# Three slots of a routed layer give only their logits; their outputs are computed in the next stage's search

## The diff under test

In slots 2, 4 and 6 the output products have only the 8 logit columns. The relu output of these slots, their gate and a copy of their expert's w2 (loaded by SyncE in slots 5, 7 and 9) are kept in tiles of the second stage. The 24 missing products of 384 columns stand between TensorE's steps of the first search, in place of ten of the keep_busy products; ScalarE scales and stores their results, and the first gather of rows waits for that. In these slots VectorE evacuates the next slot's transposed rows ahead of the gate's steps, and ScalarE asks for the rows after them one slot sooner. Slots up to 6 are written out (up to 10 on SyncE). On TensorE and VectorE the loop over the slots that always exist has no condition, and the rest stand in nested conditions.

```diff
@@ -65,6 +65,8 @@
+LATE = 2, 4, 6
+LATE_LOADS = 5, 7, 9
@@ first_layer: the loops @@
-    def loop(eng, body):
-
-        for i in range(AHEAD + 1):
+
+    def loop(eng, body, written=LATE[-1] + 1):
+
+        for i in range(written):
             body(i, i % 2, i // 2)
...
+    def loop_nested(eng, body, written=LATE[-1] + 1):
+
+        for i in range(written):
+            body(i, i % 2, i // 2)
+        eng.wait_ge(s_plan, SLOT_STEPS)
+        used = eng.value_load(last_slot[0:1, E - 1:E], min_val=NT, max_val=SLOTS + AHEAD)
+        turn = written // 2
+        sure = (NT - written + 1) // 2
+        with eng.Fori(0, sure) as j:
+            body(2 * j + written, 1, j + turn)
+            body(2 * j + written + 1, 0, j + turn + 1)
+
+        def rest(j):
+            if j < (SLOTS + AHEAD - written) // 2:
+                with eng.If(used > 2 * j + written):
+                    body(2 * j + written, 1, j + turn)
+                    body(2 * j + written + 1, 0, j + turn + 1)
+                    rest(j + 1)
+        rest(sure)
+        return eng.snap((used // 2) * 2)
...
@@ first_layer, on_sync @@
+            if isinstance(i, int) and i in LATE_LOADS:
+                k = LATE_LOADS.index(i)
+                expert = sp.value_load(slot_expert[0:1, LATE[k]:LATE[k] + 1], min_val=0, max_val=E - 1)
+                sp.dma_start(w2d[:, k, :, :], io["w2"][bass.ds(expert, 1), :, :].rearrange(
+                    "o (m p) n -> p (o m) n", p=P)).then_inc(s_w2d, 16)
-        last = loop(sp, body)
+        last = loop(sp, body, LATE_LOADS[-1] + 2)
...
@@ first_layer, on_scalar @@
-            if not is_slot(i, 0):
+            if not is_slot(i, 0) and late(i) is None:
                 load_x(i + 1, 1 - q, turn if q == 0 else turn + 1)
...
-                act.activation(hid_t[:, half * g:half * (g + 1), :], p_h[g][:, :, :], ACT.Relu).then_inc(s_relu, 1)
+                hid = hid_t if late(i) is None else hid_d[:, late(i), :, :]
+                act.activation(hid[:, half * g:half * (g + 1), :], p_h[g][:, :, :], ACT.Relu).then_inc(s_relu, 1)
...
+            if isinstance(i, int) and late(i + 1) is not None:
+                load_x(i + 2, q, turn + 1)
             act.wait_ge(s_y, i + 1 + CREDIT)
+            if late(i) is not None:
+                act.sem_inc(s_out[q], 16)
+                return
             act.dma_start(io["y_rows"][bass.ds(place(i, shifted) * P, P), :], y_row[:, q, :]).then_inc(s_out[q], 16)
...
@@ first_layer, on_vector @@
+            if late(i) is not None:
+                x_evac(i + 1, 1 - q)
             gate(i, q)
-            if not is_slot(i, 0):
+            if not is_slot(i, 0) and late(i) is None:
                 x_evac(i + 1, 1 - q)
             dve.wait_ge(s_o, i + 1 + CREDIT)
             logits_out(i, q)
+            if late(i) is not None:
+                dve.tensor_copy(gate_d[:, late(i):late(i) + 1], col[:, q, 12:13]).then_inc(s_y, 1)
+                return
...
-        last = loop(dve, body)
+        last = loop_nested(dve, body)
...
@@ first_layer, on_tensor @@
-                ins = pe.matmul(p_o[:, :], hid_t[:, m, :],
-                                w2s[:, bass.ds(half, 1), m, :].rearrange("p o n -> p (o n)"),
-                                start=(m == 0), stop=(m == KF - 1))
+                if late(i) is None:
+                    ins = pe.matmul(p_o[:, :], hid_t[:, m, :],
+                                    w2s[:, bass.ds(half, 1), m, :].rearrange("p o n -> p (o n)"),
+                                    start=(m == 0), stop=(m == KF - 1))
+                else:
+                    ins = pe.matmul(p_o[:, HD:HD + E], hid_d[:, late(i), m, :],
+                                    w2s[:, bass.ds(half, 1), m, HD:HD + E].rearrange("p o n -> p (o n)"),
+                                    start=(m == 0), stop=(m == KF - 1))
             ins.then_inc(s_o, 1)
-        loop(pe, body)
+        loop_nested(pe, body)
...
@@ second_layer @@
+    hid_d = keep["hid_d"] = sb("hid_d", [P, len(LATE), KF, P], F32)
+    w2d = keep["w2d"] = sb("w2d", [P, len(LATE), KF, HD], F32)
+    gate_d = keep["gate_d"] = sb("gate_d", [P, len(LATE)], F32)
...
         pool.wait_ge(keep["s_rows"], 1)
+        pool.wait_ge(keep["s_late_out"], 16 * len(LATE))
         get(0)
...
+        def late_out(k):
+
+            act.wait_ge(s_late, k + 1)
+            act.activation(o_row[:, 0, k, :], p_o[k % 2][:, :], ACT.Copy, scale=gate_d[:, k:k + 1]).then_inc(s_late_ev, 1)
+            act.wait_ge(s_late_ev, k + 1)
+            act.dma_start(io["y_rows"][bass.ds((LATE[k] - shifted) * P, P), :], o_row[:, 0, k, :]
+                          ).then_inc(keep["s_late_out"], 16)
...
+        def late_y(at):
+
+            for f in at:
+                k, m = f // KF, f % KF
+                if f == 0:
+                    pe.wait_ge(keep["s_w2d"], 16 * len(LATE))
+                if m == 0 and k >= 2:
+                    pe.wait_ge(s_late_ev, k - 1)
+                ins = pe.matmul(p_o[k % 2][:, :], hid_d[:, k, m, :], w2d[:, k, m, :], start=(m == 0),
+                                stop=(m == KF - 1))
+                if m == KF - 1:
+                    ins.then_inc(s_late, 1)
+
+        late_y(range(0, 3))
         pe.wait_ge(s_v, HIGH)
         pe.transpose(p_m[0:1, :], high[:, :], ident[:, :]).then_inc(s_bound, 1)
+        late_y(range(3, 4))
         pe.wait_ge(s_v, BOUND)
         pe.matmul(p_m[:, 0:1], ones[0:1, :], bound[0:1, :], start=True, stop=True).then_inc(s_bound, 1)
+        late_y(range(4, 6))
         for k in range(len(FAR)):
             count(0, k)
             digit(0, k)
+            late_y(range(6 + 2 * k, min(8 + 2 * k, 13)))
         total(0)
+        late_y(range(13, 16))
         rank(0)
-        keep_busy(pe, 10, p_h[2][:, 0:P], ident)
+        late_y(range(16, 24))
         tables(0, 5)
         keep_busy(pe, 15, p_h[2][:, 0:P], ident)
```

More of the change, by code:

```diff
@@ L1276, in first_layer @@
     x_in, x_t, hid_t, shift, s_plan = (keep[n] for n in ("x_in", "x_t", "hid_t", "shift", "s_plan"))
+    hid_d, w2d, gate_d, s_w2d = (keep[n] for n in ("hid_d", "w2d", "gate_d", "s_w2d"))
     y_row, w2g, col, lg, ex, square = (keep[n] for n in ("y_row", "w2g", "col", "lg", "ex", "square"))
@@ L1287, in first_layer @@
     SCALE, GATE = 9, 13
-    PAIRS = (SLOTS + AHEAD - 3) // 2
-    def loop(eng, body):
-        for i in range(AHEAD + 1):
+    def loop(eng, body, written=LATE[-1] + 1):
+        for i in range(written):
             body(i, i % 2, i // 2)
@@ L1295, in loop @@
         used = eng.value_load(last_slot[0:1, E - 1:E], min_val=NT, max_val=SLOTS + AHEAD)
[L1296 to L1300, removed]
+        turn = written // 2
+        with eng.Fori(0, (SLOTS + AHEAD - written) // 2) as j:
+            with eng.If(used > 2 * j + written):
[7 more added lines that the diff above has]
+        used = eng.value_load(last_slot[0:1, E - 1:E], min_val=NT, max_val=SLOTS + AHEAD)
+        turn = written // 2
+        sure = (NT - written + 1) // 2
[4 more added lines that the diff above has]
+            if j < (SLOTS + AHEAD - written) // 2:
+                with eng.If(used > 2 * j + written):
+                    body(2 * j + written, 1, j + turn)
+                    body(2 * j + written + 1, 0, j + turn + 1)
+                    rest(j + 1)
+        rest(sure)
         return eng.snap((used // 2) * 2)
@@ L1309, in is_slot, with late @@
         return isinstance(i, int) and i == n
+    def late(i):
+        return LATE.index(i) if isinstance(i, int) and i in LATE else None
     def on_sync(sp):
@@ L1636, in second_layer @@
     s_verdict = sem("b_verdict", False)
+    s_late = sem("b_late", False)
+    s_late_ev = sem("b_late_ev", False)
     def rows_out(eng):
@@ L1713, in o_evac @@
             act.activation(o_row[:, p % 2, i, :], p_o[(TE * p + i) % 2][:, :], ACT.Copy).then_inc(s_oev, 1)
+        def late_out(k):
[4 more added lines that the diff above has]
+                          ).then_inc(keep["s_late_out"], 16)
+        shifted = act.value_load(keep["shift"][0:1, 0:1], min_val=0, max_val=AHEAD)
+        for k in range(len(LATE)):
+            late_out(k)
         for i in range(TE):
@@ L2450, in program @@
                 "s_slot": [sem(f"s_slot{i}", False) for i in range(2)], "s_wg": sem("s_wg", False), "s_rows": sem("s_rows", False),
-                "s_ends_known": sem("s_ends_known", False), "s_redo": sem("s_redo", False)}
+                "s_ends_known": sem("s_ends_known", False), "s_redo": sem("s_redo", False),
+                "s_w2d": sem("s_w2d", False), "s_late_out": sem("s_late_out", False)}
         def stage(f, *more):
@@ L2467, in program @@
         attend = stage(attention, general(attention_any, route_any))
+        second = stage(second_layer, general(assign_any) + general(second_any))
         first = stage(first_layer)
-        second = stage(second_layer, general(assign_any) + general(second_any))
         with nc.Block(no_gpsimd_drain=True) as block:
```

## What the kernel has to compute

```python
def _moe_ref(x, expert_emb, tau, w1, w2):
    ...
    expert_idx = np.argmax(logits, axis=1)
    ...
    for e in range(E):
        mask = expert_idx == e
        ...
        h = np.maximum(x[mask] @ w1[e], 0.0)
        out[mask] = gate_w[mask, None] * (h @ w2[e])

def _moe2_ref(x, w_gate, w1, w2):
    ...
    logits = x @ w_gate
    order = np.argsort(-logits.flatten())
    for idx in order:
        tok, e = (int(idx) // E, int(idx) % E)
        if assigned[tok] >= 0 or counts[e] >= cap:
            continue
        assigned[tok] = e
        counts[e] += 1
    ...
    for e in range(E):
        mask = assigned == e
        h = np.maximum(x[mask] @ w1[e], 0.0)
        out[mask] = h @ w2[e]
```

## Where the time went without the edit

| what | us |
|---|---|
| median of 3 runs | 801.56 (799.66 to 803.03) |
| the profiled execution | 800.12, span 798.1 |
| TensorE busy | 765.8 (96%) |
| VectorE busy | 433.6 (54%) |
| ScalarE busy | 321.8 (40%) |
| first layer, from its first output product to the last slot's logits | 174.8 to 472.3 |
| first search, up to the first gather of rows | 474.98 to 504.12 |

### Its profile

The page is one execution under the profiler, slowest core; times in us unless marked ns, Lnnn a source line. Parts: engine busy times, 40 slices in busy tenths (PEclk is TensorE's granted clock), DMA queues, the critical chain, the costliest instruction groups (busy, mean ns, idle before and its releaser), DMA issues.

```text
span 798.1 us, 17197 instructions
## 1 busy us (share of the span) xinstructions
PE 765.8 (96%) x5988; PEld 563.2 (71%) x5989; DVE 433.6 (54%) x1161; ACT 321.8 (40%) x815; POOL 141.3 (18%) x152
## 2 busy tenths in 40 slices
PE   8999999997999999999999975999999999999998
PEld 7878888786788777788777854855666565656654
DVE  8999999854233332323332347676757686674000
ACT  5879788844443444433444420112121212112120
POOL 5131444240000000000000000103222131402201
PEclk9999999999999999999999995999999999999999
DMA  8989899546657575657575420441515051527100
GB/s 280 328 277 384 316 381 326 203 154 230 228 178 258 190 270 192 199 202 272 188 266 185 157 84 17 173 158 60 179 41 197 21 197 47 182 104 275 48 21 32
DMA packets 68848, 149.61 MB, mean 187 GB/s; under 512 B 4968, under 2 KB 37104, under 8 KB 68784
## 3 DMA queue, kind: packets, MB, share of 16 engines
q1 hardware_dynamic: 53952, 114.03, 40.6%
q0 software_dynamic: 6912, 23.75, 8.7%
q10 hardware_dynamic: 7920, 10.99, 4.3%
HBM read 130.06 MB, written 18.69 MB: 186 GB/s over the span
## 4 chain that ended last, share of the span: by engine, by line
PE 70%; DVE 4%; issue 2%; DMA 2%; ACTq 1%; POOL 0%; ACT 0%; DVEq 0%; POOLq 0%
PE p_o L1508 17%; PE p_h L1497 16%; PE p_gh L1981 15%; PE p_go L2011 15%; PE p_search L1934 2%; DVE reach L1769 1%; PE p_turn L1475 1%; PE p_gx L1968 1%; PE p_gh L1995 1%; DMA x_in<-sorted_rows 1%; PE p_rows L1960 1%; DMA sorted_rows<-rows,pos 1%; DVE row_is L1832 1%; PE p_search L1946 0%; DMA out<-o_row,table 0%
## 5 line engine op out<-in xcount | busy, mean ns | idle before, releaser
L1508 PE MATMUL p_o<-w2s,hid_t 128*128 (+1 forms) x432 | 152.6, 497 | 2.9 <-ACT hid_t L1379 2.9
L1497 PEld LDWEIGHTS p_h<-x_t,w1s 128*128 128x128 f32 x1248 | 143.4, 192 | 7.2
L1497 PE MATMUL p_h<-x_t,w1s 128*128 128x128 f32 x1248 | 143.5, 275 | 0.0
L2011 PE MATMUL p_go<-w2s,g_hid 128*128 128x384 f32 x384 | 131.4, 489 | 0.0
L1981 PE MATMUL p_gh<-g_t,w1s 128*128 128x384 f32 x366 | 126.4, 494 | 0.0
L1508 PEld LDWEIGHTS p_o<-w2s,hid_t 128*128 128x128 f32 x432 | 78.8, 192 | 49.2 <-issue 4.5
L2011 PEld LDWEIGHTS p_go<-w2s,g_hid 128*128 128x128 f32 x384 | 70.4, 190 | 42.4
L1981 PEld LDWEIGHTS p_gh<-g_t,w1s 128*128 128x128 f32 x366 | 66.7, 190 | 43.8 <-issue 6.1
L1379 ACT ACTIVATE hid_t<-p_h 128x512 f32<-128x512 f32 x52 | 31.0, 597 | 153.0 <-PE p_h L1497 135.4
L1720 ACT ACTIVATE g_hid<-p_gh 128x384 f32<-128x384 f32 x64 | 31.4, 491 | 110.2 <-PE p_gh L1981 106.3
L1433 DVE TENSOR_SCALAR col<-col 128x1 f32<-128x1 f32 x27 | 4.2, 154 | 130.5 <-ACT ex L1383 130.5
(11 more groups left out here) (274 smaller groups left out, 1020.5 us busy)
## 6 DMA issues: line engine op xcount, KB each, us to landing
w1s<-in_w SPq DMA_DIRECT2D x28, 1536.0 KB, 6.5
kr_t<-in_kr_t SPq DMA_DIRECT2D x24, 512.0 KB, 5.6
w2t<-in_w_t SPq DMA_DIRECT2D x16, 768.0 KB
w1s<-in_w1b SPq DMA_DIRECT2D x8, 1536.0 KB, 6.5
w2s<-in_w2b SPq DMA_DIRECT2D x8, 1536.0 KB, 10.1
w2s<-in_w POOLq DMA_DIRECT2D x12, 768.0 KB, 7.3
w_pad<-in_w_t SPq DMA_DIRECT2D x24, 256.0 KB, 7.9
v_pad<-in_v_pad SPq DMA_DIRECT2D x24, 256.0 KB, 9.1
```

The lines of the kernel that those rows point to most:

```text
L1497: ins = pe.matmul(p_h[g][:, m, :], w1s[:, q, a, f:f + P], x_t[:, q, a, :], start=(a == 0), stop=(a == KD - 1))
L1508: ins = pe.matmul(p_o[:, :], hid_t[:, m, :], w2s[:, bass.ds(half, 1), m, :].rearrange("p o n -> p (o n)"), start=(m == 0), stop=(m == KF - 1))
L2011: ins = pe.matmul(p_o[n % 2][:, :], hid[:, m, i * P:(i + 1) * P], w2s[:, p % 2, m, 0:HD], start=(m == 0), stop=(m == KF - 1))
```

## Forecast, written ahead of the run

TensorE was taken to bound the first layer. Shorter output -11.3 us, close fits +0.9, late rows +1.5, nested conditions -1, search even: about -10 us, so 791.5 us, range 787.5 to 797.

## Measured

New time over old: 0.9893, so faster.

The changed kernel takes 792.85 us (median of six executions), the kernel before 802.17 us in the same runs. The ratio is 0.9893, 95% interval 0.9876 to 0.991, so about 8.6 us faster; the medians lie 9.3 us apart. One execution of the changed kernel took 1283.8 us at a mean granted clock of 0.556 and counts in the median but not in the ratio, which compares fast executions with fast ones. The forecast was 791.5 us in a range of 787.5 to 797. The profiled execution took 792.33 us, span 790.6 against 798.1.

A forecast was written before the change was run, and what follows sets the result against it.

The forecast's parts named there:

- The price of a short product: First layer, TensorE: an 8-column output product costs as much as a 128-column one, 5.52 / 48 = 0.115 us.
- the allowance of 0.3 us: Per changed slot: 0.3 us because the next rows' relu, transposes and copy fit the shorter output closely.
- The waits from the w2 copies: Slots 5 to 10: rows come late because the three copies add 4.7 MB beside w1, about 1.5 us lost.
- 11.3 - 0.9 - 1.5: First-layer slots: 11.3 us saved by shorter output, less 0.9 us for close fits and 1.5 us for late rows.
- The search was even: First search: 16.8 us of moved work fits TensorE's waits; full clock shortens counts, some pieces delay steps by tenths; net zero.
- the strongest way to the other side: First search: clock stays at 1.2 GHz, moved work takes 33.6 us, overruns by some 12 us, ending at 804; held unlikely.
- The nested loop ends: Between VectorE's last slot and the search: nested conditions may take about 1 us off the 1.86 us.
- the main term: Slots 2, 4 and 6: output takes 1.8 us instead of 5.6, 3.8 us less each, 11.3 us for three.

## Afterwards

### Why the prediction was right

**The main cause is the shorter output of slots 2, 4 and 6.** With all 392 columns computed there again, and everything else as changed, the kernel took 801.21 us, ratio 0.9992 (0.9971 to 1.0013) to the kernel before; the changed kernel's is 0.9893 (0.9876 to 0.991). About 8 of the 8.6 us hang on these columns (0.0099 of 802 us).

**The price of a short product was right.** An output product of 8 columns has the same weights to load as one of 128. I priced an 8-column instruction like a 128-column one, 0.115 us; it took 0.96 / 8 = 0.12 us, and slots 2 and 4 became 3.5 us shorter each, as forecast with the allowance of 0.3 us. The Trainium skill, page "TensorE: Matmul & The Clock Gate", section "LDWEIGHTS (loading the stationary operand)", gives the weight load a time by its columns alone, which makes about 107 ns for 128 as an estimate. The trace's 0.12 us lies about 12% above it.

**The waits from the w2 copies were there, of the size forecast.** SyncE loads a copy of w2 for each of the three shortened slots, and I allowed 1.5 us for rows that come late behind them in slots 5 to 10. In slot 5 TensorE waited 0.82 us for rows and the slot took 1.1 us longer than before. With the copies six slots later that wait went, and 1.15 us more was spent between slot 8 and the search. The Trainium skill, page "DMA: Bandwidth & Descriptors", section "Queues, rings and completion order", says that a DMA engine takes the queues it has work for in turn; that fits rows that landed in 6.2 us with the copy under way and in 3.7 us with it moved away.

**A term of the sum was missing in slots 6 and 7.** I let slot 6 give 3.5 us as well and nothing be lost behind it. It gave 2.3, because TensorE's loop is now entered behind an output of 1.9 us, too short to cover the entry: 1.13 us idle. Then the clock fell and slot 7's hidden products took 1.55 us more. So the sum had put at nothing what the long output of slot 6 had covered, about 2.7 us. With TensorE's slots written out two further, gap and low clock there were gone, and yet the kernel took 793.54 us (ratio 0.9896): TensorE then waited 1.99 us for the rows of slot 8, which came late behind a w2 copy, and the clock fell after that wait. Only with the copies moved away too did slot 7 run free, and the search started at 463.89 instead of 466.30. The slots gave 7.1 us where I had summed 11.3 - 0.9 - 1.5 = 8.9. The loop entry and the copy stood behind each other, and removing one alone brought nothing. (The copies cost 0.4 us less in slot 5 than allowed, and slot 3 gave 0.4 us that I had not counted.) With both removed the kernel took 792.65 us (ratio 0.9875, 0.9843 to 0.9907), which is not clear of noise either; there the profile lost its gain again in the search.

**The search was even, as forecast.** It took 29.48 us to its first gather against 29.14, with the clock at full. Leaving out 21 of the 24 moved products gave 794.7 us (ratio 0.991, 0.9883 to 0.9937), no gain; but without them the search ran at half clock, so this shows that the work and the higher clock that it brings balance, and not that the work alone costs nothing. What I gave as the strongest way to the other side, a clock of 1.2 GHz throughout the search that costs 12 us, did not come in any profile, but a part of it did. In two of the six profiles of kernels with the moved products (the one with the copies later and TensorE's slots written out further, and the one with the plain loops) the clock fell to half for some 10 us of the search, which then took 31.6 and 31.4 us. From VectorE's first `reach` (the comparison that TensorE's first count waits for) to the gather these two took 27.7 and 27.5 us, the other four 24.9 to 25.0, so such a fall costs about 2.6 us and not 12: the clock comes back after some 10 us, and in that time only two groups of four moved instructions run slow throughout (2.93 us instead of 1.56). What decides whether it falls is open.

**The nested loop ends were sized half right.** With the slots at the loop's end in nested conditions, VectorE's 1.86 us before the search went entirely, where I had said about 1 us. But TensorE stopped for 0.97 us after its first four moved instructions, and VectorE's first `reach` came 0.6 us later. That leaves 1.3 us by the traces. The stop is not there with plain loops, but it is not there either with nested conditions and TensorE's slots written out two further, so nesting alone is not its cause, which stays open. With plain loops the kernel took 792.73 us (ratio 0.9891, 0.9871 to 0.9911), so the times neither show nor exclude the 1.3 us.

**The total came out close because the main term was right and the missing ones are small beside it, with some luck.** The slots gave 1.8 us less than summed, and the loop ends gave 0.9 us more in the profile, which hid half of that. After the gather the changed kernel's profile lost another 0.8 us, most of it where TensorE waits for gathered rows beside w1 and w2 loads. By the profiles the gain is 7.5 us against about 10 forecast, by the ratio 8.6 us. That landing time varies between profiles without a cause that I could find: TensorE did not wait in the profile before nor in the one with plain loops, and waited 0.4 to 1.6 us in the six others.

### What to carry to other kernels

Work of the engine that sets the pace can be moved into a stretch where it waits for another one, even between short dependent steps, if each piece is no longer than the wait it fills; here some 17 us of it cost 0.3 us net, the higher clock included. Check the length of the pieces at the low clock too: at 2.93 us a piece no longer fitted, and the steps behind it came late. Then look at what the long work had covered: loop entries, late loads and row transfers behind the shortened stage, which here took back about 3.8 us where 1.5 was forecast. Such covers lie in layers, so one of them removed alone may show nothing; read in the trace what the engine waits for next.

### What the runs showed of the hardware

- Entering a loop cost TensorE 1.12 to 1.35 us of idle time in four profiles where an output of 1.9 us stood in front of it, and nothing that shows in the four where an output of 5.6 us did.
- In slots 3 to 8, where TensorE is otherwise always busy, the clock fell to 1.2 GHz after single waits of 1.12 (in two kernels), 1.13 and 1.99 us and cost 1.55 to 1.7 us each time. It did not fall after waits of up to 0.9 us, nor after two of 1.35 and 1.46 us.
- Asked beside a w1 load and a w2 copy, 198 KB of rows landed in 5.4 to 6.9 us, each in slots 4 to 7; in slots 1 to 8 of the kernel before the median was 2.8 us. Without a copy, but beside GpSimd's loads of a new expert's w2, rows took 5.5 us (before) and 5.7 us (changed kernel, slot 3).
- More TensorE work mostly went with a higher clock: the search ran at full clock in four of the six profiles with the moved products, and at half in both without them. Over the executions that the ratios compare, the mean clock of the whole kernel was 0.987 to 0.998 with the products and 0.974 to 0.983 without.
